# GpSimd's work beside the attention given to VectorE, key copies to ScalarE, and other slots for them

## The diff under test

- The scaling of keys and queries, the key products, the low parts of the sixteen pieces of softplus weights and the low parts of the softplus tiles go from GpSimd to VectorE. The bound on the keys' growth is taken in the same operation as the product. GpSimd keeps the experts' weight pieces and the adding of outputs.
- The copies of the turned keys go from VectorE to ScalarE.
- LEAD goes from 28 to 30 and the stages are renumbered. The turning of keys and queries keeps its slots; what stands ahead of it comes one or two slots earlier. The query products have a buffer for each chunk.
- In a slot TensorE makes the hidden tile, then the output products of the tile four slots back, and then the attention's products. Before, the attention's products stood between the two.

```diff
-LEAD = 28
-SPAN = 28
+LEAD = 30
+SPAN = 29
...
+HI_STAGE = (3, 3, 6, 8, 10, 11, 12, 15, 15, 19, 20, 22, 23, 24, 25, 26)
+LO_STAGE = (6, 6, 9, 11, 11, 13, 18, 19, 20, 22, 23, 24, 26, 27, 28, 29)
...
 def turn_stage(p, c):
 
-    return 15 if c == 0 else 18 if p == 0 else 22
-
...
+    return 17 if c == 0 else 20 if p == 0 else 24
...
+HI_AT, LO_AT, EXPERT_LO_AT = {}, {}, {}
+for _j in range(RING):
+    HI_AT.setdefault(HI_STAGE[_j] - LEAD, []).append(_j)
+    LO_AT.setdefault(LO_STAGE[_j] - LEAD, []).append(_j)
+for _j in range(RING, PIECES):
+    HI_AT.setdefault(expert_piece_slot(_j), []).append(_j)
+    EXPERT_LO_AT.setdefault(expert_piece_slot(_j), []).append(_j)
...
-        qp = sb("qp", [P, H, 2, D], F32, att)
+        qp = sb("qp", [P, B, H, 2, D], F32, att)
...
 
         @block.gpsimd
         def _(pool):
...
-                if s in (14, 15):
-                    c = s - 14
...
-                    wait(pool, "kv", 2 * p + c - 1)
-                    pool.tensor_tensor(kp[:, c, :, 0, :], heads(b_k, c), heads(t2, c), ALU.mult
-                                       ).then_inc(done["k_re"], 1)
-                    pool.tensor_tensor(kp[:, c, :, 1, :], heads(b_k, c), heads(t3, c), ALU.mult
-                                       ).then_inc(done["k_im"], 1)
-
             def lo_piece(j):
                 pool.wait_ge(w_hi, j + 1)
                 pool.tensor_tensor(wl[:, j % RING, :], w_raw[:, j % RING, :], wh[:, j % RING, :].bitcast(F32),
-                                   ALU.subtract).then_inc(w_lo, 1)
-
-            def lo_of(g):
-                pool.wait_ge(g_hi, g + 1)
-                pool.tensor_tensor(gl[:, g % NG, :], sp[:, g % NH, :], gh[:, g % NG, :].bitcast(F32),
-                                   ALU.subtract).then_inc(g_lo, 1)
+                                   ALU.subtract).then_inc(we_lo, 1)
...
                 pool.tensor_tensor(acc[:, :, cols], yo[:], acc[:, :, cols], ALU.add).then_inc(y_added, 1)
 
-            for g in range(-LEAD, TILES):
-                if 0 < g <= S_TILES:
-                    lo_of(g - 1)
-                for p, s in stages_at(g):
-                    attention(p, s)
-                for j in PIECES_AT.get(g, ()):
+            for g in range(S_TILES - RING, TILES):
+                for j in EXPERT_LO_AT.get(g, ()):
...
-                    for c in range(B):
+                if s in (6, 7):
+                    for c in range(B) if p == 0 and s == 6 else (s - 6,) if p else ():
...
-                if s == 7:
+                if s == 8:
...
-                if s == 9:
+                if s == 10:
...
-                if s == 13:
+                if s == 14:
...
                             wait(act, f"tq{hh}", n)
                             act.copy(qt[:, 4 * hh:4 * hh + 4, :].rearrange("p h t -> p (h t)"),
                                      bank_of(p, u + hh, c)[0:2 * D, :]).then_inc(done[f"qt{hh}"], 1)
+                    for hh in range(2):
+                        if s == s0 + hh:
+                            wait(act, f"tk{hh}", n)
+                            wait(act, f"a{hh}", n - 1)
+                            act.copy(kt[:, 4 * hh:4 * hh + 4, :].rearrange("p h t -> p (h t)"),
+                                     bank_of(p, u + 2 + hh, c)[0:2 * D, :]).then_inc(done[f"kt{hh}"], 1)
                     if s == s0 + 3:
                         wait(act, "y", n)
...
+                if s in (7, 9):
+                    for cs, n in parts(p):
+                        if s == 7:
+                            wait(dve, "exp_nl", 2 * p + cs.stop)
+                            landed(dve, "ld_k", p, cs)
+                            stt(b_k[:, cs, :], growth[:, cs, :], GROWTH_MAX, b_k[:, cs, :], ALU.min, ALU.mult, "k_e")
+                        else:
+                            landed(dve, "ld_q", p, cs)
+                            wait(dve, "exp_l", 2 * p + cs.stop)
+                            dve.tensor_tensor(b_q[:, cs, :], b_q[:, cs, :], t3[:, cs, :], ALU.mult
+                                              ).then_inc(done["q_e"], 1)
...
-                if s == 12:
+                if s == 13:
...
                 for c in range(B):
                     n, u, s0 = 2 * p + c + 1, 11 * c, turn_stage(p, c)
-                    if s == s0:
-                        wait(dve, "tk0", n)
-                        wait(dve, "a0", n - 1)
-                        dve.tensor_copy(kt[:, 0:4, :].rearrange("p h t -> p (h t)"), bank_of(p, u + 2, c)[0:2 * D, :]
-                                        ).then_inc(done["kt0"], 1)
-                    if s == s0 + 1:
-                        wait(dve, "tk1", n)
-                        wait(dve, "a1", n - 1)
-                        dve.tensor_copy(kt[:, 4:8, :].rearrange("p h t -> p (h t)"), bank_of(p, u + 3, c)[0:2 * D, :]
-                                        ).then_inc(done["kt1"], 1)
...
-                for c in range(B):
-                    if s == 14 + 2 * c:
-                        n = 2 * p + c + 1
-                        wait(dve, "cos", c + 1 if p == 0 else p + 2)
-                        wait(dve, "q_e", c + 1 if p == 0 else p + 2)
-                        wait(dve, "tq1", n - 1)
...
-                                          ).then_inc(done["q_im"], 1)
+                if s in (15, 16):
+                    c = s - 15
+                    n = 2 * p + c + 1
+                    wait(dve, "cos", c + 1 if p == 0 else p + 2)
+                    wait(dve, "q_e", c + 1 if p == 0 else p + 2)
+                    wait(dve, "tq1", n - 2)
+                    dve.tensor_tensor(qp[:, c, :, 0, :], heads(b_q, c), heads(t2, c), ALU.mult).then_inc(done["q_re"], 1)
+                    dve.tensor_tensor(qp[:, c, :, 1, :], heads(b_q, c), heads(t3, c), ALU.mult).then_inc(done["q_im"], 1)
+                    wait(dve, "kv", n - 2)
+                    dve.tensor_tensor(kp[:, c, :, 0, :], heads(b_k, c), heads(t2, c), ALU.mult).then_inc(done["k_re"], 1)
+                    dve.tensor_tensor(kp[:, c, :, 1, :], heads(b_k, c), heads(t3, c), ALU.mult).then_inc(done["k_im"], 1)
+
+            def lo_piece(j):
+                dve.wait_ge(w_hi, j + 1)
+                dve.tensor_tensor(wl[:, j % RING, :], w_raw[:, j % RING, :], wh[:, j % RING, :].bitcast(F32),
+                                  ALU.subtract).then_inc(w_lo, 1)
+
+            def lo_of(g):
+                dve.wait_ge(g_hi, g + 1)
+                dve.tensor_tensor(gl[:, g % NG, :], sp[:, g % NH, :], gh[:, g % NG, :].bitcast(F32),
+                                  ALU.subtract).then_inc(g_lo, 1)
 
...
                     minus_abs(g)
                 if 0 < g <= S_TILES:
                     add_relu(g - 1)
+                if 1 < g <= S_TILES + 1:
+                    lo_of(g - 2)
                 if g > SF and g % SF == LAG and g <= S_TILES + LAG:
                     p = g // SF - 1
                     dve.wait_ge(x2_hi, p + 1)
...
                                       ALU.subtract).then_inc(x2_lo, 1)
                 for p, s in stages_at(g):
                     attention(p, s)
+                for j in LO_AT.get(g, ()):
+                    lo_piece(j)
                 if g >= S_TILES:
                     e, tb, f = expert_of(g)
                     dve.wait_ge(g_hi, g + 1)
...
                         pe.matmul(bank_of(p - 1, 9 + c)[:, 0:DM], tri, t3[:, c, :], start=True, stop=True
                                   ).then_inc(done["sum_l"], 1)
-                if s == 12:
...
                     elif p:
                         wait(pe, "xl", n - 1)
-                    turn("tq", use(0), qp, 0)
+                    turn("tq", use(0), qp[:, c], 0)
                     if c == 0:
                         wait(pe, "frac", n)
                     elif p and p + 1 < PAIRS:
                         wait(pe, "exp_nl", n + 1)
-                    turn("tq", use(1), qp, 1)
+                    turn("tq", use(1), qp[:, c], 1)
                     wait(pe, "k_im", n)
                     if c == 0:
                         wait(pe, "frac", n + 1)
...
-                        pe.wait_ge(w_lo, j + 1)
+                        pe.wait_ge(we_lo, j - RING + 1)
...
                 ahead = 0 < g < S_TILES and g % SF == LAG + 1
                 if g >= 0 and not ahead:
                     hidden(g)
-                for p, s in stages_at(g):
-                    attention(p, s)
                 if 0 <= g < S_TILES and g % SF == LAG:
                     hidden(g + 1)
                 if g >= LAG:
                     outputs(g - LAG)
+                for p, s in stages_at(g):
+                    attention(p, s)
             last_outputs()
```

More of the change, by code:

```diff
@@ L55, with expert_piece_slot @@
 FIRST, LAST = 32, 0
-def piece_slot(j):
-    if j < RING:
-        return (2, 3, 4, 5, 6, 8, 9, 16, 17, 18, 19, 20, 21, 22, 23, 24)[j] - LEAD
+HI_STAGE = (3, 3, 6, 8, 10, 11, 12, 15, 15, 19, 20, 22, 23, 24, 25, 26)
+LO_STAGE = (6, 6, 9, 11, 11, 13, 18, 19, 20, 22, 23, 24, 26, 27, 28, 29)
```

(41 more changed lines are left out.)

## What the kernel has to compute

```python
# decaying complex linear attention, 8 heads of 48, one step per token
mag = sqrt(a_re**2 + a_im**2); scale = minimum(mag, 0.999) / (mag + 1e-06)
S_re, S_im = a * S + outer(k_t, v_t)          # a = scaled complex decay, per head and row
y_t = q_t @ S_re
# softplus layer, 384 -> 2048 -> 384
g = maximum(h, 0) + log1p(exp(-abs(h)));  x2 = g @ w_out      # h = y @ w_in
# four experts, 384 -> 1024 -> 384 each
out = sum over e of p_e * (maximum(x2 @ w1[e], 0) @ w2[e])    # p: normalized shares per token
```

## Baseline

| | before |
|---|---|
| time, median of 3 | 886.73 us (886.66 to 886.97) |
| profiled execution, its own time / its span | 880.6 us / 878.8 us |
| TensorE matmuls busy | 762.2 us (87%) |
| VectorE / ScalarE / GpSimd busy | 348.9 / 336.8 / 263.0 us |
| GpSimd, low part of a weight piece, 128x768 (L565), mean | 1.97 us |
| GpSimd, low part of a softplus tile, 128x256 (L570), mean | 0.84 us |
| GpSimd, one key product, 128x384 (L558, L560), mean | 1.00 and 1.04 us |
| VectorE, a subtraction of 128x768 (L735), mean | 0.95 us |
| VectorE, one query product, 128x384 (L840, L842), mean | 0.66 and 0.75 us |
| VectorE, one key copy, 96x512 (L807, L812), mean | 0.69 and 0.68 us |

### Profiler output for the unedited kernel

The page is one execution under the profiler, slowest core; times in us unless marked ns, Lnnn a source line. Parts: engine busy times, 40 slices in busy tenths (PEclk is TensorE's granted clock), DMA queues, the critical chain, the costliest instruction groups (busy, mean ns, idle before and its releaser), DMA issues.

```text
span 878.8 us, 11123 instructions
## 1 busy us (share of the span) xinstructions
PE 762.2 (87%) x4436; PEld 661.9 (75%) x4436; DVE 348.9 (40%) x572; ACT 336.8 (38%) x622; POOL 263.0 (30%) x201
## 2 busy tenths in 40 slices
PE   1281689799798988879999999999999999999996
PEld 0171589688698877879998877877877877878775
DVE  5877455556536645643333122122122122121222
ACT  7345556556645556454572321122111311111110
POOL 4757224315125134232282420034010530110110
PEclk9985699899989989899999999999999999999998
DMA  9311101010110110000040500310022000000111
GB/s 311 109 36 36 36 19 37 20 37 20 36 37 1 55 37 2 19 1 1 2 144 2 169 13 13 108 48 12 1 66 91 12 12 1 13 12 1 48 37 39
DMA packets 41489, 37.16 MB, mean 42 GB/s; under 512 B 2808, under 2 KB 39896, under 8 KB 41432
## 3 DMA queue, kind: packets, MB, share of 16 engines
q1 hardware_dynamic: 41432, 36.39, 13.5%
HBM read 33.98 MB, written 2.38 MB: 41 GB/s over the span
## 4 chain that ended last, share of the span: by engine, by line
PE 70%; DVE 12%; ACT 8%; issue 8%; POOL 2%; DMA 0%; SPq 0%; DVEq 0%; ACTq 0%; POOLq 0%
PE h_bank L1049 9%; PE h_bank L1050 9%; PE h_bank L1051 9%; PE x_bank L1083 7%; PE x_bank L1077 7%; PE x_bank L1074 7%; DVE t L720 3%; PE o_s L1074 3%; PE o_s L1077 3%; PE o_s L1083 3%; PE x_bank L954 2%; PE x_bank L948 2%; PE x_bank L1014 2%; PE x_bank L1008 2%; DVE yo L880 2%
## 5 line engine op out<-in xcount | busy, mean ns | idle before, releaser
L1049 PE MATMUL h_bank<-xh,wl 128*128 128x256 f32 (+1 forms) x576 | 198.1, 344 | 5.2 <-DVE xl L832 5.2
L1050 PE MATMUL h_bank<-xl,wh 128*128 128x256 f32 (+1 forms) x576 | 196.3, 341 | 0.0
L1051 PE MATMUL h_bank<-xh,wh 128*128 128x256 f32 (+1 forms) x576 | 196.0, 340 | 0.0
L898 DVE SCALAR_TENSOR_TENSOR gel<-h_bank,geh 128x512 fp32r<-128x512 f32 x96 | 66.4, 692 | 309.1 <-ACT geh L708 309.1
L708 ACT ACTIVATE geh<-h_bank 128x512 fp32r<-128x512 f32 x96 | 57.3, 597 | 315.7 <-PE x_bank L1083 308.0
L570 POOL TENSOR_TENSOR gl<-sp,gh 128x256 fp32r<-128x256 f32 x96 | 80.3, 837 | 242.2 <-ACT gh L689 242.2
L565 POOL TENSOR_TENSOR wl<-w_raw,wh 128x768 fp32r<-128x768 f32 x48 | 94.2, 1971 | 183.7 <-ACT wh L683 183.7
L1049 PEld LDWEIGHTS h_bank<-xh,wl 128*128 128x128 f32 x576 | 112.7, 196 | 17.3 <-DVE xl L832 5.9
L1050 PEld LDWEIGHTS h_bank<-xl,wh 128*128 128x128 f32 x576 | 112.4, 195 | 11.4 <-issue 0.3
L1051 PEld LDWEIGHTS h_bank<-xh,wh 128*128 128x128 f32 x576 | 112.1, 195 | 11.3
L699 ACT ACTIVATE sp<-sp 128x256 f32<-128x256 f32 x96 | 40.0, 416 | 135.2 <-DVE sp L849 135.2
(11 more groups left out here) (114 smaller groups left out, 1051.0 us busy)
## 6 DMA issues: line engine op xcount, KB each, us to landing
w_raw<-weights SPq DMA_DIRECT2D x96, 192.0 KB, 3.6
share<-shares SPq DMA_DIRECT2D x12, 256.0 KB, 3.3
b_ai<-im_rows SPq DMA_DIRECT2D x5, 384.0 KB, 3.2
b_ar<-re_rows SPq DMA_DIRECT2D x5, 384.0 KB, 3.3
b_k<-k_rows SPq DMA_DIRECT2D x5, 384.0 KB, 3.2
b_q<-q_rows SPq DMA_DIRECT2D x5, 384.0 KB, 3.2
b_v<-v_rows SPq DMA_DIRECT2D x5, 384.0 KB, 3.5
out_t<-acc SPq DMA_DIRECT2D x8, 192.0 KB, 2.4
```

The costliest lines, as they stand in the source:

```text
L898: dve.scalar_tensor_tensor(gel[:, g % NG, :], h_bank[g % NH][:], 0.0, geh[:, g % NG, :].bitcast(F32), ALU.max, ALU.subtract).then_inc(ge_l ...
L1049: pe.matmul(dst, w_l[:, k, :], xh[:, k, cols], start=k == 0, stop=False)
L1050: pe.matmul(dst, w_h[:, k, :], xl[:, k, cols], start=False, stop=False)
L1051: mm = pe.matmul(dst, w_h[:, k, :], xh[:, k, cols], start=False, stop=k == KC - 1)
```

## Timing with the edit

Run time went down by 3.9%.

The kernel after took 851.79 us (median of 4, 848.65 to 855.44) against 886.69 us for the kernel before: a ratio of 0.9613, interval 0.9571 to 0.9655. Its profiled execution has a span of 850.0 us, against 878.8 us.

What follows compares the result with a forecast made beforehand. Ahead of the experts' part TensorE was taken as busiest but not full, waiting for attention inputs. Some 10 us of start, 20 of waits and a few by the clock, together about 33, gave 854 us, 832 to 876 in 8 of 10.

Steps and rivals of the forecast that it cites:

- a shorter start: Ahead of the softplus slots: VectorE, freed of slowing beside GpSimd, makes the start some 10 us shorter.
- a clock that falls less often: Main part: TensorE's granted clock falls less often, giving a few us beyond the 20 us of waits.
- nothing in the experts' part: From near 493 us on: TensorE is full there, so this part keeps its time.
- the 20 us: 77 to 441 us: of TensorE's 48.1 us of waits, less 15.1 us at the start, 20 were to go.
- earlier stages: Softplus part: products made one to two slots before they are turned, counted toward the 20 us of waits to go.
- the balance: VectorE, first 90 us: some 20 us of work added, about 26 us of slowing removed, start some 10 us shorter.
- the 8 forecast: Main part: VectorE gets about 8 us more work per 16 tiles and stays well under full.
- some 23: Softplus part: 20 us of TensorE's waits to go, plus a few more by the clock.
- The step that failed: Softplus slots: TensorE does output products before waiting for the attention, counted toward the 20 us of waits to go.
- its way to end slower: 80 attention slots: VectorE waits in order, its later work is late, TensorE loses 32 us; kernel 905 us; slower: 0.11.

## Review

### Why the prediction was right, and where it was not

Forecast was 854 us, from 886.7: some 10 us from a shorter start, some 20 us from waits of the softplus part, a few from a clock that falls less often, and nothing in the experts' part. Measured were 851.8 us. The time came out near, but in part by luck: the 20 us were put down to earlier stages and to TensorE's new order, and the runs give them to the moved work.

A slot is the work of one hidden tile; slot 0 is the first of the softplus layer. The profiled executions, in us:

| kernel | start of slot 0 | slots 0 to 80 | of these TensorE busy | from slot 80 on |
|---|---|---|---|---|
| before | 89.7 | 338.9 | 292.6 | 450.2 |
| only the work moved between engines | 78.0 | 317.9 | 283.3 | 450.7 |
| that, with GpSimd kept busy on a tile of its own | 104.2 | 324.7 | 290.5 | 451.6 |
| the change without TensorE's new order | 77.3 | 317.2 | 289.0 | 450.4 |
| after | 76.2 | 323.0 | 290.9 | 450.8 |

**The main cause: the work that left GpSimd. VectorE is no longer slowed beside it, and TensorE no longer waits for its products.** With only the work moved from GpSimd to VectorE (and the key copies to ScalarE) the kernel took 851.3 us against 885.3 us, a gain of 33.9 us and as much as the full change. It has two parts.

Ahead of slot 0 it is the slowing, as forecast. VectorE's operation of 768 columns on two tiles in SBUF took 2.44 us while GpSimd worked and 0.94 us alone; after, it takes 0.95 us. When GpSimd was kept busy beside the moved work, with operations of the old sizes at the old places on a tile of its own for which nobody waited, the kernel took 880.7 us against 885.0 us, and slot 0 began 26.2 us later than without them. In a stretch of that kernel the two engines' operations of 768 columns came in turn, one of each in about 2.15 us. The Trainium skill, page "SBUF — State Buffer", section "SBUF: two separate sides", says that VectorE (in some modes, or with two inputs in SBUF, against a GpSimd operation that reads SBUF) and GpSimd share a pair of ports as an exclusive lock and that the loser is fully blocked; the trace agrees, with 0.95 us alone against 2.22 us in turn. A VectorE operation with an input in PSUM kept its 0.55 us there.

In slots 0 to 80 the slowing is the smaller part. With GpSimd busy beside the moved work they still took 14.2 us less than before; the slowing accounts there for the other 6.8 of the 21.0 us. What went with the moved work is TensorE's wait of 14.9 us for GpSimd's key products; whether because such a product is shorter on VectorE (0.55 us against about 1.0) or because it stands elsewhere in an engine's list stays open. So the whole price of a busy GpSimd, 29.3 us (851.3 to 880.7), must not be read as what the slowing cost the old kernel: the moved work beside a busy GpSimd loses 14.5 us ahead of slot 0 and gains 14.2 us behind it, and the two nearly cancel. The test was made on the kernel with only the work moved, not on the full change.

**The start: right in kind, 13.5 us instead of 10.** The first softplus slot began at 76.2 us instead of 89.7 us, with sixteen weight pieces of 0.95 us added to VectorE. Of the balance, 20 us of added work against 26 us of slowing removed, both terms were near. Summed over VectorE's operations up to slot 0, each less the shortest time of its kind, the slowing was 29.0 us before and 1.1 us after; what is left of VectorE's busy time there grew by 17.4 us when the work was moved (39.5 to 56.9 us). These sums are estimates. In the main part VectorE got 22.4 us more over 80 slots, some 4.5 us per 16 tiles instead of the 8 forecast.

**Slots 0 to 80: about 16 us instead of some 23, and for another reason.** They took 338.9 us before and 323.0 us after. The waits that were to go did go: GpSimd's key products 14.9 us to none, query products 10.4 to 2.2 us, the later phase sums 7.7 us (22.8 less 15.1) to none. But others came in their place, 12.0, 9.2 and 7.2 us. And the moved work alone, with neither earlier stages nor a new order, took these slots to 317.9 us. The term of 20 us is what was wrong: together, stages and order gave nothing that could be told from zero (851.3 and 851.8 us).

**The step that failed: that TensorE gains by doing the output products before it waits for the attention.** It loses by it. With the old order put back, and all else of the change kept, the kernel took 846.0 us against 851.8 us. With the new order added to the moved work alone it took 861.6 us against 851.3 us. In the full change it hid 11.3 us of waits for the query copies (12.0 to 0.7) and brought 11.0 us for the low part of the finished softplus output and 6.2 us for the softplus halves. Putting a product later in TensorE's list also puts later whatever it feeds; and the output products that now come first have a wait of their own at every pair's end. The prediction had part of this, the softplus halves made late, as its way to end slower, at 32 us, which was too much.

**The earlier stages: right in sign, but small.** With the old order on TensorE, the new stages took the kernel from 851.3 us to 846.0 us, in the same comparison. Taken in this order the change is three parts: moved work 33.9 us, new stages 5.3 us, new order a loss of 5.7 us, and the last two cancel. Where the 5.3 us arise the profiles do not show: in the profiled executions slots 0 to 80 differ by 0.7 us, since 6.3 us less of idle time stand against 5.7 us more of TensorE's busy time.

**The clock: not seen in the kernel after.** In the stretches 181 to 233 and 285 to 337 us the granted clock went from 0.97 and 0.90 to 0.93 and 0.87. TensorE's busy time over the whole kernel stayed at 765 us (762 before), and the gain is idle time that went. With only the work moved it was otherwise: the granted clock in slots 0 to 80 was 0.96 instead of 0.91, and 9.3 of the 21.0 us gained there are TensorE's busy time. The new stages gave this back (289.0 us busy, clock 0.93). Why is open.

**The experts' part: right.** From slot 80 to the end it took 450.2 us before and 450.8 us after.

**The key copies on ScalarE** were not priced in the prediction by themselves. With them left on VectorE, and only the rest of the work moved, the kernel took 848.7 us against 851.3 us, with overlapping intervals: they carry no part of the gain that could be measured. In the kernel after, TensorE waits 9.2 us for them.

### What to carry to other kernels

Before giving an engine off the critical path a share of elementwise work, look at how long the other engine's operations take while it runs. Ahead of slot 0, GpSimd's help cost VectorE more (some 29 us of slowing) than the work itself did when VectorE took it over (some 17 us): an operation of 0.95 us took 2.2 to 2.4 us beside it. A cheap test is to keep the suspect engine busy on a tile that nobody reads. Read its result by stages: here 26.2 of its 29.3 us lay ahead of the first softplus slot.

When several parts of a change are made at once and the time falls, one of them may still be a loss. Here the fastest of the kernels is the change without its new order on TensorE, 846.0 us. An engine that "does something useful while it waits" delays all that hangs on the postponed work, and the useful thing may have a wait of its own.

### What the runs showed of the hardware

GpSimd and VectorE, both with operations of 768 float32 columns on SBUF tiles, took turns, each at about 2.15 us, where VectorE's takes 0.95 us alone. This held although GpSimd worked on a tile that VectorE never touched. GpSimd's own operation of this size took 1.84 us in the experts' part, so a pair in turn (2.15 us) is shorter than 0.95 and 1.84 us one after the other: by these numbers VectorE is not held for all of GpSimd's operation. A VectorE operation of 768 columns with one input in SBUF (`b_ar`) was slowed too, 2.16 us beside GpSimd in the kernel before and 0.55 us in the kernel after. VectorE's operation on `h_bank` in PSUM and `xh` in SBUF, 384 columns, took 0.55 us whether GpSimd worked or not.

Busy time and kernel time did not grow alike: VectorE's busy time rose by 46.4 us with GpSimd busy beside it (379.2 to 425.6 us), and the kernel's time by 29.3 us (851.3 to 880.7), most of it ahead of the first softplus slot.
